# Even-pair tiles of an attention and MLP kernel moved 16 bytes off a 64-byte boundary

### What does this kernel compute?

```python
q_assign = np.argmax(np.einsum('bhsd,hcd->bhsc', q_n, c_n), axis=-1)
k_assign = np.argmax(np.einsum('bhsd,hcd->bhsc', k_n, c_n), axis=-1)
mask = q_assign[:, :, :, None] == k_assign[:, :, None, :]
scores = np.where(mask, scale * np.matmul(q, k.transpose(0, 1, 3, 2)), -1e9)
attn = softmax(scores)                     # written out with max, exp and sum
x = (attn @ v) as [1536, 512]
# first MLP, d_ff 1536
xn = x / rms * rms_g
g, val = xn @ w_gate, xn @ w_val
y = (g * sigmoid(g) * val) @ w_out
# second MLP, d_ff 2048
r = np.maximum(y @ w_in, 0.0)
out = (s * r * r + b) @ w_out2
```

### What does the change do?

Each of the eight tiles is allocated 16 elements (64 bytes per partition) longer. The tiles of index 0 are then used from their fifth element on, those of index 1 from their first. No instruction is added, removed or moved; the addresses in them change.

```diff
-        q1, k1, q2, k2 = ([sb(f"{n}_{i}", [P, 2, S], F32R) for i in range(2)] for n in ("q1", "k1", "q2", "k2"))
+        def heads(name, shift):
+
+            return sb(name, [P, 2 * S + 16], F32R)[:, shift:shift + 2 * S].rearrange("p (h s) -> p h s", h=2)
+
+        q1, k1, q2, k2 = ([heads(f"{n}_{i}", 0 if i else 4) for i in range(2)] for n in ("q1", "k1", "q2", "k2"))
```

### Where does the old version spend its time?

One profiled execution on the slowest core, in us unless ns is written; L12 is line 12 of the kernel. 1 busy time (PEld: TensorE's weight loads), 2 busy tenths in 40 slices (PEclk: granted clock), 3 DMA queues, 4 the chain that ended last, 5 costly groups with the idle time before them and its releaser, 6 DMA issues.

```text
span 810.4 us, 11628 instructions
## 1 busy us (share of the span) xinstructions
PE 783.7 (97%) x3769; PEld 604.8 (75%) x3769; DVE 510.0 (63%) x881; ACT 341.3 (42%) x590; POOL 204.2 (25%) x151
## 2 busy tenths in 40 slices
PE   2799999999999999999999999999999999999997
PEld 1566666676657888788888888878888888878885
DVE  1667777757866555576776545476775554566664
ACT  4366776667663323243334322243334222233331
POOL 5299999987871000000000200000000000000000
PEclk9999999999999999999999999999999999999999
DMA  4244344441424222222234232222224323122321
GB/s 154 78 108 124 83 123 121 115 109 42 115 67 159 85 103 78 77 79 105 85 122 158 99 106 86 70 78 104 92 103 148 138 78 116 52 79 103 104 90 52
DMA packets 38006, 80.82 MB, mean 100 GB/s; under 512 B 6232, under 2 KB 10328, under 8 KB 37968
## 3 DMA queue, kind: packets, MB, share of 16 engines
q1 hardware_dynamic: 37776, 80.26, 31.1%
q10 hardware_dynamic: 192, 0.10, 0.1%
HBM read 62.98 MB, written 3.15 MB: 82 GB/s over the span
## 4 chain that ended last, share of the span: by engine, by line
PE 94%; ACT 1%; DVE 1%; DMA 1%; SPq 1%; issue 1%; ACTq 0%; POOL 0%; DVEq 0%; POOLq 0%
PE psum L993 8%; PE psum L999 8%; PE psum L994 8%; PE psum L847 8%; PE psum L837 6%; PE psum L1011 5%; PE psum L1012 5%; PE psum L1026 5%; PE psum L1027 5%; PE psum L1017 5%; PE psum L1031 5%; PE psum L822 4%; PE psum L972 4%; PE psum L973 4%; PE psum L977 4%; PE psum L825 4%
## 5 line engine op out<-in xcount | busy, mean ns | idle before, releaser
L602 DVE TENSOR_REDUCE m_half<-psum 128x1 f32<-128x384 f32 x192 | 104.4, 557 | 60.9 <-PE psum L837 60.5
L415 ACT ACTIVATE p_all<-psum 128x384 f32<-128x384 f32 x192 | 87.6, 487 | 63.6 <-PE psum L825 61.6
L993 PE MATMUL psum<-x_hi,q 128*128 128x512 f32 x288 | 112.3, 390 | 0.0
L344 POOL TENSOR_TENSOR acc<-acc,p_all 128x768 f32<-128x768 f32 x60 | 110.0, 1833 | 8.3 <-ACT p_all L415 4.2
L994 PE MATMUL psum<-x_hi,k 128*128 128x512 f32 x288 | 112.1, 389 | 0.0
L741 DVE TENSOR_TENSOR acc<-p_all,psum 128x512 f32<-128x512 f32 x36 | 24.7, 687 | 126.2 <-ACT p_all L525 126.2
L475 ACT ACTIVATE q<-raw 128x512 fp32r<-128x512 f32 x84 | 53.2, 633 | 109.2 <-PE psum L1031 68.6
L837 PE MATMUL psum<-k,q 80*128 80x384 f32 x192 | 76.7, 407 | 13.7 <-DMA k<-rows_t 9.5
L525 ACT ACTIVATE p_all<-psum 128x512 f32<-128x512 f32 x36 | 21.6, 599 | 159.6 <-PE psum L999 159.6
L675 DVE TENSOR_TENSOR k<-raw,q 128x512 fp32r<-128x512 f32 (+1 forms) x84 | 76.7, 914 | 0.6 <-ACT q L469 0.6
L999 PE MATMUL psum<-x_lo,q 128*128 128x512 f32 x288 | 77.0, 389 | 0.0
(11 more groups left out here) (122 smaller groups left out, 1451.8 us busy)
## 6 DMA issues: line engine op xcount, KB each, us to landing
raw<-w_dram SPq DMA_DIRECT2D x132, 256.0 KB, 2.9
raw<-w_dram SPq DMA_DIRECT2D x36, 512.0 KB, 3.6
raw<-qk_dram SPq DMA_DIRECT2D x8, 768.0 KB, 4.4
vv<-v_dram SPq DMA_DIRECT2D x8, 384.0 KB, 3.4
k<-k SPq DMA_DIRECT2D x8, 384.0 KB, 3.5
q<-lo SPq DMA_DIRECT2D x8, 384.0 KB
x_t<-x_h SPq DMA_DIRECT2D x32, 96.0 KB, 2.2
out_dram<-p_all SPq DMA_DIRECT2D x12, 256.0 KB, 2.4
```

The lines of the kernel that those rows point to most:

```text
L344: g.tensor_tensor(acc[h % 2][:], first[:], p_of(h, i)[:], ALU.add).then_inc(added, 1)
L415: s.activation(p_of(h, kt)[:, HALF * e:HALF * e + HALF], psum[:, n % NS, 0:HALF], ACT.Exp, scale=SCALE).then_inc(exped, 1)
L602: d.tensor_reduce(m_half[:, w // 2, w % 2:w % 2 + 1], ps_max[w % NM], AX.X, ALU.max).then_inc(max_taken, 1)
L993: t.matmul(bank, wi_hi[par][:, q], x_hi[:, c, :], start=(c == 0), stop=False)
```

### How fast was the old version?

| | before |
|---|---|
| median of three runs | 814.41 us |
| the profiled execution's own time | 812.39 us |
| its span | 810.4 us |
| TensorE products busy | 783.7 us (97%), 3,769 |
| TensorE weight loads busy | 604.8 us (75%), 3,769 |
| VectorE busy | 510.0 us (63%) |
| ScalarE busy | 341.3 us (42%) |
| GpSimd busy | 204.2 us (25%) |
| chain that ended last | TensorE 94% |
| granted TensorE clock, mean | 0.998 |

### What did the forecast say?

TensorE was taken to set the pace behind the attention, 2,448 products at 226 ns, 553 us. Longer loads hidden plus up to 0.5 us of transfer waits summed to 0 to 1 us: 814.5 us, range 806 to 823.

### Did it help?

New time over old: 1.0109, so slower.

The median went from 814.70 us to 823.46 us (822.36 to 824.27), a ratio of 1.0109 with a 95% interval of 1.0089 to 1.0129: slower by 8.8 us. The forecast was 814.5 us and no change.

What follows compares the result with a forecast made beforehand.

Steps and rivals of the forecast that it cites:

- no change: Whole kernel: 814.5 us, within 0.2% of before, chance 0.43; faster had 0.27 and slower 0.30.
- the streamed operands lie in other tiles and keep their alignment: TensorE's products behind the attention: only weight loads start off the old boundary; streamed operands there stay aligned.
- A longer load is still under 226 ns: hidden.: TensorE's 2,448 products behind the attention: weight loads may grow from 188 to 212 ns, under the 226 ns spacing, costing nothing.
- The way to slower that was named: Same products: loading and streaming share one read path, a quarter of 24 ns shows, 6 ns x 2,448 = 15 us, 829 us.
- The half microsecond that the prediction allowed for these transfers: Attention, 384 KB transfers: half of the maxima's 9.5 us wait belongs to even pairs; a tenth more would be 0.5 us.
- the doubt about the spacing: TensorE's products behind the attention: the 38 ns are no real reserve; 6 ns per product would give 829 us.

### Why was the prediction wrong?

- **The main cause.** The MLPs are paced by the distance between the starts of TensorE's products, and this distance grew from a mean of 226.9 ns to 230.9 ns in 2,448 products: 3.9 ns (before rounding) x 2,448 = 9.5 us, against 9.4 us read from the first and the last product, and 8.8 us between the medians. It grew because weights and streamed operands no longer lie in SBUF as they did. Every run that met two conditions kept the 227 ns: weights and stream at equal places modulo 512 bytes, and starts on multiples of 64. The change breaks both. With the padding of 64 bytes alone, which breaks only the first, the kernel took 825.0 us beside 815.5; with all operands of the MLPs moved on by 16 bytes alike, which breaks only the second, 827.6 beside 814.9; with all of them moved on by 64 bytes, which breaks neither, 814.6 beside 814.8. The two losses do not add: the change breaks both and takes 823.5. Nor does every product pay: in the changed kernel the first MLP's input stage (the products with x) takes 227.2 to 228.3 ns, by token group, in steps with weights in q1 and k1, and 231.7 to 232.7 in steps with q2 and k2.

- **The step that failed: "the streamed operands lie in other tiles and keep their alignment".** The prediction looked at each operand alone, and only at its 16 bytes. It passed over the other half of the change, the 64 bytes of padding in each of the eight tiles, because the starts of the unshifted ones stay multiples of 64. But these tiles were 12 x 512 bytes long before, so all operands stood at equal places modulo 512, and the padding moved each by another 64. That alone is worth the whole loss: 825.0 us beside 815.5, against 823.5 beside 814.7 for the change. Nor do the words fit the code everywhere: in the output stage of the second MLP, 576 of the 2,448 products, the shifted tiles hold the stream and the loaded weights lie in tiles that did not shift.

- **"A longer load is still under 226 ns: hidden."** The estimate was a load of 212 ns instead of 188, within the 38 ns to the next start. The load stayed at 188 ns, and the products moved apart all the same; the idle time in front of the loads of one group rose from 12.3 to 13.3 us. The slack beside a load says how long it may take, not whether load and stream slow each other. Nor does a start off the boundary by itself make a weight load cost: with the even tiles alone 16 bytes on, the first MLP's input stage ran at 233.4 ns in the first token group and at 226.8 in the second.

- **The way to slower that was named had the right place and the wrong trigger.** It supposed a read path shared by loading and streaming, with 6 ns per product and 829 us. The loss is in that spacing, and 3.9 ns, not 6. That it needs weights that cross one more 64-byte piece is refuted by the padding alone, with every start on a multiple of 64. Moving only x by 16 bytes, with all weights where they were, took 819.4 us beside 814.9, and the loss began in the products that stream x. Instructions of other engines are not needed for it: with all operands moved on by 16 bytes, the distance in the first MLP's input stage was 230.7 ns whether VectorE, ScalarE or GpSimd ran or not. That loading and streaming meet on a common path is a guess that no run here shows, and it would not by itself explain two paces at the same addresses; why these places cost stays open.

- **What was right.** VectorE and ScalarE kept 685 and 633 ns in the shifted tiles, the 384 KB transfers took 3.6 us for 3.5, and the maxima's wait was 9.5 us in both. The half microsecond that the prediction allowed for these transfers rested on a misreading: the 9.5 us are waits for the 24 KB cluster rows (k<-rows_t), and there are sixteen transfers of 384 KB, eight of them for even pairs. As the waits did not grow, this did not move the result. The attention ended 2.5 us later in the profiled executions, of which 1.6 us are a longer stretch at the lower of the two clock levels, behind products that stream a single column. The length of this stretch also differs between executions of one kernel: the kernel before took 812.6 us at a mean granted clock of 0.998 and 816.3 us at 0.993. The remaining 0.9 us was not taken apart.

- **The range and chances.** 806 to 823 us ended half a microsecond below the result, and "no change" had 0.43 on the ground that every changed length was hidden. For a part in which one engine runs without any idle time, each nanosecond of its pace counts 2.4 us, so the doubt about the spacing was the larger term.

The Trainium skill, "SBUF — State Buffer", section "Operand start alignment", says that an operand need only start at a multiple of its element size, and that this is a rule of what is allowed, with nothing timed. The runs agree with the first part, and put a price on what it leaves open: 1.6% with the MLPs' operands all moved on by 16 bytes alike.

### What carries over to other kernels?

In a part that TensorE paces without idle time, look at the addresses of weights and streamed operands together: their starts modulo 64 and their distance modulo 512 moved this kernel by up to 1.6% with no instruction changed. Padding a tile moves every tile behind it, so pad by a multiple of 512 bytes, which kept the pace here, or compare the distances of starts before and after. And a change of addresses is read from start to start of the paced engine: the products' mean length on the page went only from 390 to 392 ns, and their idle time stayed at 0.0 us.

### What did the hardware show that was not expected?

- The distance of products isn't a fixed function of the addresses. With only the even tiles 16 bytes on, the same stage at the same addresses kept 233.4 ns in the first token group and 226.8 ns in the second. In the kernel that moves only x, the distances in the products with x repeat in fours, 230.0, 227.6, 234.0 and 235.0 ns, and the stage behind needed about six products to come back to 227 ns. So the pace may settle into one of several patterns, and addresses may decide which can be reached; this reading is not shown, nor what sets them.
- In two steps of the second token group the changed kernel keeps 227.5 ns with weights in q1 and k1 (16 and 144 bytes from x modulo 512) and takes 232.5 ns with q2 and k2 (272 and 400 bytes). Distances of 64 bytes for all even tiles cost 1.6%; which distances are good was not mapped, and 512 is the spacing at which this kernel was fast, not a proved period.
- A mean loss of 3.9 ns per product leaves no mark in the profile's waits: idle time in front of the products is 0.0 us before and after.
